# The same arithmetic in another order around the tiles that multiply x by W_in with seven products

## What was changed

The block products and the sums are the same; what differs is by which operations, engines and in which order they are made. T1 is taken from the raw W_in while GpSimd splits it (one subtraction per row of blocks instead of three operations). T2, T3 and T4 follow before the first normalisation, except for the last two operations of T4. VectorE no longer makes T4. Three quarters of W_out are split by ScalarE and VectorE at the end of the attention instead of by GpSimd. The sums of x for the first pair of tiles come before the normalisation of group 1, of which GpSimd does two rows and VectorE one. One turn instead of two stands ahead of the first pair of tiles, one ahead of the second, and six follow the third. ScalarE loads the tables of Sqrt and Exp ahead of their use, and both ScalarE and VectorE have another order of work around the tiles. The first product with W_in waits for the quarters of W_in one by one.

```diff
+        T_SLOT = {T2: 0, T4: 1, T1: 2, T3: 3}
         X_AT = {A11: (0, 0), A12: (0, 1), A21: (1, 0), A22: (1, 1)}
         W_AT = {B11: (0, 0), B12: (0, 1), B21: (1, 0), B22: (1, 1)}
 
-        T_HIGH_AFTER, T_LOW_AFTER = {T1: 6, T2: 10, T3: 16}, {T1: 10, T2: 10, T3: 16}
+        T_HIGH_AFTER, T_LOW_AFTER = {T1: 2, T2: 6, T3: 12, T4: 16}, {T1: 6, T2: 14, T3: 12, T4: 16}
...
-        TURNS_BEFORE = ((KF, KF + 1), (KF + 2,), ())
-        LATE_TURN = KF + 3
+        TURNS_BEFORE = ((KF,), (KF + 1,), ())
+        LATE_TURN = KF + 2
...
-            return 1 if g == 0 else TG - 1 if g >= HALVES else TG
+            return 1 if g == 0 else TG - 1
...
+                if i < KH:
+
+                    pool.tensor_tensor(wt[:, T_SLOT[T1], i, :], win_raw[:, i, 512:1024], win_raw[:, i, 0:512],
+                                       ALU.subtract).then_inc(wt_sums, 1)
+                    pool.wait_ge(wt_sums, i + 1)
                 split(win_raw[:, i, :], win_hi[:, i, :], win_lo[:, i, :], win_hi_done, win_split, i)
...
+            finish_v(7, 0, SUBS)
             finish_win(2)
-            finish_v(7, 0, SUBS)
             finish_win(3)
-            for i in range(KF // 2):
-                split_wout(i)
+            split_wout(0)
...
+            def wt_begin(dst, x, y):
 
                 for i in range(KH):
-                    d = wt[:, T_ORDER.index(dst), i, :]
-                    high, low = (w_part(w, x, i).bitcast(F32) for w in (win_hi, win_lo))
+                    taken = w_part(win_hi, y, i).bitcast(F32) if y in W_AT else wt[:, T_SLOT[y], i, :]
+                    wt_add(dst, i, w_part(win_hi, x, i).bitcast(F32), taken, ALU.subtract)
+
+            def wt_finish(dst, x, y):
+
+                for i in range(KH):
+                    d = wt[:, T_SLOT[dst], i, :]
+                    wt_add(dst, i, d, w_part(win_lo, x, i).bitcast(F32), ALU.add)
                     if y in W_AT:
-                        wt_add(dst, i, high, w_part(win_hi, y, i).bitcast(F32), ALU.subtract)
-                        wt_add(dst, i, d, low, ALU.add)
                         wt_add(dst, i, d, w_part(win_lo, y, i).bitcast(F32), ALU.subtract)
-                    else:
-                        wt_add(dst, i, high, wt[:, T_ORDER.index(y), i, :], ALU.subtract)
-                        wt_add(dst, i, d, low, ALU.add)
 
...
-            pool.wait_ge(kv_in_psum, PAIRS)
             pool.wait_ge(q_in_psum, PAIRS)
-            pool.wait_ge(win_split, KD)
-            wt_sum(T1, B12, B11)
+            wt_begin(T2, B22, T1)
+            wt_finish(T2, B22, T1)
+            wt_begin(T3, B22, B12)
+            wt_finish(T3, B22, B12)
+            wt_begin(T4, B21, T2)
             normalise_rows(0)
-            wt_sum(T2, B22, T1)
-            wt_sum(T3, B22, B12)
-            normalise_rows(1)
+            wt_finish(T4, B21, T2)
             pool.wait_ge(h_in_psum, 4 * TG)
             pool.wait_ge(xlo_ready, HALVES * PAIRS)
-            for t in range(TG):
+            x_sums(0)
+            normalise_rows(1)
+            for t in range(1, TG):
                 x_sums(t)
             normalise_rows(2)
+            normalise_rows(3)
             w2in_blocks(0)
-            normalise_rows(3)
             y_blocks_a(0)
             y_blocks_b(0)
...
+            def wout_high(i):
+                act.wait_ge(wout_loaded[i], 16)
+                act.wait_ge(vmean_ready, 2 + MEANS)
+                act.activation(wout_hi[:, 2 * i:2 * i + 2, :], wout_raw[:, 2 * i:2 * i + 2, :],
+                               ACT.Copy).then_inc(wout_hi_by_act, 1)
...
+                if u == UNITS - 1:
+                    wout_high(1)
+                    wout_high(2)
+                if u == UNITS:
+                    wout_high(3)
...
+            def load_function(f):
+
+                act.activation(spare[:, :], ident[:, 0:1], f)
...
+                    load_function(ACT.Sqrt)
                     high_turned(t.pop(0))
                 h_square(m)
-                if m % TG == TG - 1 and m > TG:
-                    if t:
-                        high_turned(t.pop(0))
-                    deviation(m // TG)
-                for c in t:
-                    high_turned(c)
-                    if c == KF - 2:
-                        wt_high(T1)
-                        wt_high(T2)
+                if m == TG:
+                    wt_high(T1)
+                    wt_high(T2)
+            high_turned(KF // 2)
             wt_high(T3)
+            deviation(1)
+            high_turned(KF // 2 + 1)
             wt_high(T4)
+            xs_high(0, S1)
+            xs_high(0, S2)
+            high_turned(KF // 2 + 2)
+            xs_high(0, S4)
+            xs_high(0, S3)
+            high_turned(KF - 1)
+            load_function(ACT.Exp)
             high_turned(KF)
-            for i in S_ORDER:
-                xs_high(0, i)
+
+            copy_h(0, 0, hu1)
+            copy_h(0, 1, hv5)
+            copy_h(0, 2, hu2)
+            xs_high(1, S1)
+            xs_high(1, S2)
+            xs_high(1, S4)
+            h_exp(2 * TG)
+            xs_high(1, S3)
+            h_exp(2 * TG + 1)
+
+            copy_h(1, 0, hu1)
             high_turned(KF + 1)
-            for t in range(TG):
-                m = 2 * TG + 2 * t
-                copy_h(t, 0, hu1)
-                if t > 0:
-                    h_square(m - 1)
-                copy_h(t, 1, hv5)
-                copy_h(t, 2, hu2)
-                if t + 1 < TG:
-                    xs_high(t + 1, S1)
-                    xs_high(t + 1, S2)
-                    xs_high(t + 1, S4)
-                h_exp(m)
-                if t == 0:
-                    high_turned(KF + 2)
-                if t == TG - 1:
-                    high_turned(LATE_TURN)
-                h_exp(m + 1)
-                h_square(m)
-                if t + 1 < TG:
-                    xs_high(t + 1, S3)
+            copy_h(1, 1, hv5)
+            copy_h(1, 2, hu2)
+            h_square(2 * TG)
+            h_square(2 * TG + 1)
+            xs_high(2, S1)
+            xs_high(2, S2)
+            xs_high(2, S4)
+            h_exp(2 * TG + 2)
+
+            copy_h(2, 0, hu1)
+            xs_high(2, S3)
+            h_exp(2 * TG + 3, (0,))
+            copy_h(2, 1, hv5)
+            copy_h(2, 2, hu2)
+            h_exp(2 * TG + 3, (1,))
+            h_square(2 * TG + 2)
+            h_square(2 * TG + 3)
+            h_exp(2 * TG + 4, (0,))
+            high_turned(LATE_TURN)
+            h_exp(2 * TG + 4, (1,))
+            h_exp(2 * TG + 5, (0,))
             high_turned(LATE_TURN + 1)
-            h_square(4 * TG - 1)
+            h_exp(2 * TG + 5, (1,))
+            h_square(2 * TG + 4)
+            high_turned(LATE_TURN + 2)
+            load_function(ACT.Sqrt)
             deviation(2)
-            high_turned(LATE_TURN + 2)
             high_turned(LATE_TURN + 3)
+            h_square(2 * TG + 5)
+            high_turned(LATE_TURN + 4)
             deviation(3)
-            high_turned(LATE_TURN + 4)
+            high_turned(LATE_TURN + 5)
...
+            def wout_low(i):
+                dve.wait_ge(wout_hi_by_act, i)
+                dve.tensor_tensor(wout_lo[:, 2 * i:2 * i + 2, :], wout_raw[:, 2 * i:2 * i + 2, :],
+                                  wout_hi[:, 2 * i:2 * i + 2, :].bitcast(F32), ALU.subtract).then_inc(wout_split, 1)
...
+                    for i in range(1, KF // 2):
+                        wout_low(i)
...
-            def wt4_sums():
-                dve.wait_ge(win_split, KD)
-                dve.wait_ge(wt_sums, T_HIGH_AFTER[T2])
-                n = 0
-                for x, y, op in ((win_hi, T2, ALU.subtract), (win_lo, T4, ALU.add)):
-                    if y == T4:
-                        dve.wait_ge(wt4_step, KH)
-                    for i in range(KH):
-                        old, part = wt[:, T_ORDER.index(y), i, :], w_part(x, B21, i).bitcast(F32)
-                        dve.tensor_tensor(wt[:, T_ORDER.index(T4), i, :], *((part, old) if y == T2 else (old, part)),
-                                          op).then_inc(wt4_step, 1)
-
             def wt_low(i):
-                n = T_ORDER.index(i)
-                dve.wait_ge(wt_hi_ready, n + 1)
-                if i in (T2, T4):
-                    dve.wait_ge(wt4_step, 2 * KH)
-                if i != T4:
-                    dve.wait_ge(wt_sums, T_LOW_AFTER[i])
+                n = T_SLOT[i]
+                dve.wait_ge(wt_hi_ready, T_ORDER.index(i) + 1)
+                dve.wait_ge(wt_sums, T_LOW_AFTER[i])
...
-                if m % TG == TG - 1 and m > TG:
-                    for c in range(3 if m == 2 * TG - 1 else 1):
-                        if t:
-                            low_turned(t.pop(0))
-                    variance(m // TG)
-                    if t:
-                        low_turned(t.pop(0))
-                    layernorm_factors(m // TG)
-                for c in t:
-                    low_turned(c)
-                    if c == KF - 2:
```

(91 more changed lines are left out.)

## What the kernel has to compute

```python
# attention: batch 2, 8 heads, 768 positions, head_dim 64
k_sum = k.reshape(B, H, nb, 32, D).max(axis=3)
v_sum = v.reshape(B, H, nb, 32, D).mean(axis=3)
scores_l = where(|i - j| < 16, scale * q @ k.T, -1e9)
scores_s = scale * q @ k_sum.T + log(32)
x = softmax(concat(scores_l, scores_s)) @ concat(v, v_sum)   # to 1536 x 512
# first layer, d_ff 1024
h = x @ w_in
solu = h * softmax(h)
ln = (solu - mean) / sqrt(var + 1e-6) * g_ln
x = ln @ w_out                                               # 1536 x 512
# second layer, d_ff 2048
h = x @ w2_in
out = elu(h) @ w2_out                                        # 1536 x 512
```

## The kernel as it stood

| | |
|---|---|
| time, median of three | 505.7 us |
| profiled execution, its own time | 504.82 us |
| its span in the profile | 503.0 us |
| TensorE busy | 481.0 us (96%) |
| VectorE busy | 330.9 us (66%) |
| ScalarE busy | 280.0 us (56%) |
| GpSimd busy | 240.1 us (48%) |
| mean granted TensorE clock | 0.989 |

### Profiler output for the unedited kernel

How to read it: one execution, slowest core, us unless ns; L and a number is a source line. 1 busy time by engine, 2 the same in 40 slices (tenths; PEclk the granted TensorE clock), 3 DMA queues, 4 the chain that set the end, 5 groups by cost and what they waited for, 6 DMA issues and landing times.

```text
span 503.0 us, 8436 instructions
## 1 busy us (share of the span) xinstructions
PE 481.0 (96%) x3120; PEld 414.8 (82%) x3120; DVE 330.9 (66%) x712; ACT 280.0 (56%) x506; POOL 240.1 (48%) x232
## 2 busy tenths in 40 slices
PE   8999899999975979899999999999999999999997
PEld 7666666788964758799998998889989889898885
DVE  3688678188663666846579569887766766676450
ACT  2788787177642766335865535765437653355432
POOL 2799999956694530793007195442133321340000
PEclk9999999999987999999999999999999999999999
DMA  9999992000000004000031221212215122120103
GB/s 216 190 208 216 221 276 107 1 0 1 1 0 1 0 1 159 11 1 1 0 126 42 85 83 44 83 43 83 85 42 192 60 85 83 44 83 1 42 1 125
DMA packets 52092, 38.29 MB, mean 76 GB/s; under 512 B 34140, under 2 KB 44380, under 8 KB 51548
## 3 DMA queue, kind: packets, MB, share of 16 engines
q1 hardware_dynamic: 52052, 37.76, 28.2%
HBM read 34.60 MB, written 3.15 MB: 75 GB/s over the span
## 4 chain that ended last, share of the span: by engine, by line
PE 61%; DVE 4%; ACT 2%; issue 1%; DMA 0%; ACTq 0%; DVEq 0%
PE bank L1696 9%; PE bank L1695 9%; PE bank L1694 9%; PE bank L1678 8%; PE bank L1679 8%; PE bank L1677 8%; PE bank L1649 2%; PE bank L1651 2%; PE bank L1650 2%; PE bank L1728 2%; PE bank L1729 1%; PE bank L1730 1%; PE bank L1635 1%; ACT eh L861 1%; DVE xs_lo L1264 1%
## 5 line engine op out<-in xcount | busy, mean ns | idle before, releaser
L678 POOL TENSOR_TENSOR wraw<-wraw 128x256 f32<-128x256 f32 x64 | 77.2, 1207 | 139.8 <-DMA wraw<-in_w_in 135.8
L1696 PE MATMUL bank<-vhi,g_lo 128*128 128x512 f32 x192 | 76.1, 396 | 0.0
L1679 PE MATMUL bank<-yhi,wlo 128*128 128x384 f32 x224 | 74.9, 334 | 0.0
L1694 PE MATMUL bank<-vhi,g_hi 128*128 128x512 f32 x192 | 74.6, 389 | 0.0
L1695 PE MATMUL bank<-vlo,g_hi 128*128 128x512 f32 x180 | 71.0, 394 | 0.0
L1678 PE MATMUL bank<-ylo,whi 128*128 128x384 f32 x210 | 70.6, 336 | 0.0
L1677 PE MATMUL bank<-yhi,whi 128*128 128x384 f32 x210 | 70.2, 334 | 0.0
L1649 PE MATMUL bank<-lnt_hi,wout_hi 128*128 128x384 f32 x128 | 46.3, 362 | 2.5 <-DVE lnt_lo L1231 2.5
L1302 DVE TENSOR_TENSOR wlo<-wraw,whi 128x896 fp32r<-128x896 f32 x30 | 39.4, 1348 | 11.5 <-ACT whi L913 11.5
L1651 PE MATMUL bank<-lnt_lo,wout_hi 128*128 128x384 f32 x128 | 43.6, 341 | 0.0
L1650 PE MATMUL bank<-lnt_hi,wout_lo 128*128 128x384 f32 x128 | 43.5, 340 | 0.0
(11 more groups left out here) (203 smaller groups left out, 1139.7 us busy)
## 6 DMA issues: line engine op xcount, KB each, us to landing
wraw<-in_w_in SPq DMA_DIRECT2D x32, 256.0 KB, 3.1
vraw<-in_w_out SPq DMA_DIRECT2D x15, 512.0 KB, 3.5
vblocks<-in_v SPq DMA_DIRECT2D x15, 256.0 KB, 5.4
kraw<-in_k SPq DMA_DIRECT2D x16, 192.0 KB, 6.4
qraw<-in_q SPq DMA_DIRECT2D x16, 192.0 KB, 4.4
out<-osb SPq DMA_DIRECT2D x12, 256.0 KB, 2.1
vw<-in_v SPq DMA_DIRECT2D x7, 384.0 KB, 7.0
win_raw<-in_w_in SPq DMA_DIRECT2D x4, 512.0 KB, 5.1
```

The lines of the kernel that those rows point to most:

```text
L678: pool.tensor_tensor(w[:, :, dst, :], w[:, :, x, :], w[:, :, y, :], ALU.subtract).then_inc(w2in_sums, 1)
L1679: last = pe.matmul(dst, wlo[s][:, i, wb, :], yhi[b][:, yb, i, :], start=False, stop=(i == KH - 1), skip_group_check=True)
L1694: pe.matmul(dst, g_hi[:, n % GSLOTS, cols], vhi[s][:, odd, :], start=first, stop=False)
L1696: last = pe.matmul(dst, g_lo[:, n % GSLOTS, cols], vhi[s][:, odd, :], start=False, stop=final)
```

## Measured

The kernel now needs 3.7% less time.

The kernel after takes 486.37 us (median of four, 485.61 to 487.43) against 505.58 us (503.27 to 506.02). The ratio is 0.963, 95% interval 0.9596 to 0.9665: faster by 19.2 us. The two profiled executions took 504.82 and 487.43 us, with spans of 503.0 and 485.6 us, so the traces have 17.4 us to explain.

The account below looks back on a forecast made before the run. TensorE was taken as the bound, held by short waits between its products. Gains of 5.8, 1.6 and 3.8 us gave 11.2 us; 1.5 us of cover and 1.5 us of loss cancelled: 494.5 us, between 488 and 501 us.

Parts of the forecast that it names:

- the largest term: At the first pair of tiles: TensorE's 5.8 us wait for parts of the sums of x was expected gone.
- The rival, the order of the lists: First pair: ScalarE's list order made the 5.8 us wait; swapping it alone should give 497 to 499 us; no chance stated.
- 1.6 of the 2.1 us: TensorE's wait for the normalised rows of group 1: 1.6 of its 2.1 us was expected gone.
- 3.8 us for the clock: Around TensorE's waits: the loss from the lowered clock, about 1.7 and 2.1 us in two 10 us stretches, expected gone.
- the 2.9 us wait for the copies of block products: TensorE's waits at the tiles: 2.9 us, listed within the 13.3 us of waits, without its own term in the sum.
- The term for the sixth turn behind the tiles: Behind the tiles: a sixth turn covers part of the 2.5 us wait for low parts, perhaps 1.5 us.
- The term for the loss: VectorE's first row maxima: delayed by three high and three low parts of W_out, costing about 1.5 us.
- all that the prediction had counted as winnable: In TensorE's stretch around the tiles: waits of 13.3 us plus the clock loss, some 17 us in all.

## Review

### Why the change is worth more than the prediction said

The prediction was 494.5 us, with a range of 488 to 501; the kernel takes 486.4. The direction and the mechanism of the largest term were right, the size was 8 us short, and the range ended 1.6 us too high: the sum gave no term to one wait that it had read.

**The main cause.** The time comes from the place where the tiles of the second batch begin. They are made in pairs, one tile of group 2 and one of group 3, with the seven block products. TensorE stood 5.8 us at the first pair, and ran it partly at 1.2 GHz (a granted clock of 0.81 over the pair), because GpSimd made the sums of x only behind the normalisation of group 1 and the in-order lists of ScalarE and VectorE held other work behind these sums. With the sums made during the turns of group 0 (the transposes of its normalised rows and their products with W_out), the pair takes 9.6 us instead of 17.8: 8.2 of the 17.4 us by which the spans differ. Reordering GpSimd's list alone in the kernel before (the sums for the first pair ahead of the normalisation of group 1, and T2 ahead of that of group 0) gave 10.0 us for this pair and a kernel 6.5 us faster (498.9 against 505.4 us). Putting only the sums back behind the normalisation in the kernel after, with their high and low parts behind turn 8 in the other two lists, gave 14.8 us for the pair and 490.1 us in all.

**The rival, the order of the lists, is part of it.** A single swap in ScalarE's list in the kernel before, the high part of turn 9 ahead of those of the sums, gave 2.8 us: the wait for the first sum fell to 1.7 us, and one of 2.3 us for a copied block product appeared, again behind the last sum. Both causes act in series, and at the first pair early sums make the order harmless (10.0 us with the old lists of ScalarE and VectorE). The Trainium skill, page TensorE: Matmul & The Clock Gate, section "Architectural detail", calls the queues of ScalarE and VectorE strict FIFO. The traces agree: VectorE stood idle 6.66 us ahead of the low part of a turn, with a finished high part of the first sum waiting behind it.

**Step by step.** The prediction added 5.8 us for that wait, 1.6 of the 2.1 us that TensorE stood ahead of turn 8 (the first of group 1, which needs its normalised rows), and 3.8 us for the clock, 11.2 us in all. Measured between landmarks it was 8.2 us for the first pair and 3.9 us between turn 7 and the pair, 12.1 us. This part of the sum held.

The step that failed is the one that left a wait out. The prediction read the 2.9 us wait for the copies of block products among 13.3 us of waits and then gave it no term in its sum. Pairs two and three gained 3.9 us (23.6 us before, 19.7 after). It was the order of ScalarE's and VectorE's work around the tiles: with the old lists of both put back in the kernel after, the pairs took 23.6 us again, the 2.9 us wait returned, and the kernel took 492.5 us. That it was ScalarE's list above all is read off the trace of the kernel before, where it made the exponentials and a square of the last tiles ahead of the first copy of the third pair; the two lists were not put back one by one.

The term for the sixth turn behind the tiles was 1.5 us, and turns 11 to 17 gained 3.2 us. With two turns ahead of the first pair again, these turns took 1.8 us longer and the kernel 487.2 us, so the sixth turn itself was sized well. The old lists cost another 0.9 us in the same turns, which no term had. The remaining 0.5 us has no single owner here.

The term for the loss came out by luck. The prediction charged 1.5 us for splitting W_out on ScalarE and VectorE, and turn 0 does begin 1.4 us later. But no wait shows up for that work. What TensorE waits for is the low part of the last quarter of W_in, 1.4 us. In the kernel before, that part was ready 2.6 us ahead of its use (at 85.7 for 88.3 us). Two subtractions for T1 (1.27 us for one) now stand ahead of it in GpSimd's list and take nearly all of that. In this execution GpSimd also sat idle for a transfer of v, for 1.88 us, against 0.18 us in the run with all three rows of group 1 on GpSimd. The two rows, first of the kernel after, then of that run:

```profile
65.26 5.46 POOL L567 TENSOR_TENSOR vblocks<-vblocks 128x1024 f32<-128x1024 f32 x5 [1.88 <-DMA vblocks<-in_v]
...
64.56 5.47 POOL L567 TENSOR_TENSOR vblocks<-vblocks 128x1024 f32<-128x1024 f32 x5 [0.18 <-DMA vblocks<-in_v]
```

TensorE's wait was 0.2 us in that run, and there was none with two turns ahead of the first pair, where GpSimd did not wait for v at all. In the two runs in which GpSimd waited 1.3 us for v, TensorE waited 1.3 and 1.4 us. So the stretch from the first row product to turn 0, 33.4 us before, took 33.7 to 35.0 us in these five executions, whose lists are the same up to there. The wait came and went with the idle time for v; no run varied that on purpose.

Added up, 0.9 us more than forecast at the first pair and ahead of it, 3.9 us for pairs two and three, and 1.7 us in the late turns, less 0.3 us more loss ahead of turn 7, make the 6.2 us between the 11.2 us of the sum and the 17.4 us between the spans. The other 1.8 us lies between the profiled executions and the medians, which differ by 19.2 us. The lower end of the range, 17.7 us under the kernel before, was about all that the prediction had counted as winnable, 17 us, and held no reserve beyond it.

**What stays open.** Between turn 7 and the first pair the kernel gained 3.9 us, of which 2.1 us is the wait for the normalised rows of group 1 and the rest the clock. Giving GpSimd all three rows of group 1 back changed nothing (486.5 us, and turn 8 still began without a wait). What is left as an explanation was only read off the traces: the three rows took GpSimd 5.46 us before, while VectorE added up T4 (a sum of blocks of W_in), and 4.55 us in that run. They also begin earlier against the turns: 0.8 us ahead of turn 7 before, and 2.7 us ahead of it in that run. Which of the moved operations achieves this was not separated, nor how much of the first pair's gain hangs on the place of T2 and how much on that of the sums of x.

### What to carry to other kernels

Follow a wait through all the in-order lists to the operation that came last, and ask of each list what stands behind it; moving the late producer into an earlier idle stretch freed two other engines here, while reordering one consumer turned a wait of 5.8 us into two of 4.0 us together. Give every wait in the stretch a term in the sum, also those that look like by-products of other engines' order: a forgotten 2.9 us wait was worth 3.9 us. Compare kernels by distances between landmarks of the limiting engine, since busy time hides a lower clock. Look for a cause of a new wait in several executions, as a transfer that comes late in one of them can be part of it, and test a suspected cause by moving that one item alone in both kernels.

### What the runs showed of the hardware

**The length of one wait does not tell whether the clock falls.** The same 2.1 us wait ahead of turn 8 was followed by a lower clock in the kernel before (0.83 over 140 to 150 us) and not with the single swap in ScalarE's list, where the same stretch had 1.00 and the dips came at 150 to 160 and 180 to 190 us instead (0.83 each). The wait of 2.5 us for a copy in the third pair went by at a clock of 1.00 over pairs two and three in the kernel before, and at 0.93 in the two kernels in which only GpSimd's list or only the swap was changed. There the dip cost about 1.5 us, a fifth of the 7.8 us that GpSimd's new list had won at the first pair. After the change the clock is 1.00 in all of these stretches.

**GpSimd and VectorE were slower while both worked on fp32 tiles of 128x1024.** The same GpSimd operations, first of the kernel before, then of the kernel after, there with VectorE's row beside them:

```profile
89.25 1.03 POOL L592 CAST wout_hi<-wout_raw 128x1024 fp32r<-128x1024 f32 x1
90.36 2.39 POOL L594 TENSOR_TENSOR wout_lo<-wout_raw,wout_hi 128x1024 fp32r<-128x1024 f32 x1
```

```profile
89.64 1.91 POOL L595 CAST wout_hi<-wout_raw 128x1024 fp32r<-128x1024 f32 x1
91.64 3.24 POOL L597 TENSOR_TENSOR wout_lo<-wout_raw,wout_hi 128x1024 fp32r<-128x1024 f32 x1
...
87.69 8.28 DVE L1193 TENSOR_TENSOR wout_lo<-wout_raw,wout_hi 128x1024 fp32r<-128x1024 f32 x3 [0.39 <-ACT wout_hi L840]
```

VectorE's subtractions over 1024 columns took 2.76 us on average here (8.28 / 3), and 1.22 us for the same shape at 154.27 us in the kernel before, where GpSimd was idle. GpSimd's cast took 1.91 us instead of 1.03 and its subtraction 3.24 instead of 2.39. A subtraction that GpSimd had begun 0.5 us ahead of VectorE's first took 2.37 us, no longer than the one before it (2.35 us). The Trainium skill, page SBUF — State Buffer, section "Who interferes with whom", says that a VectorE instruction with two SBUF inputs contends with a GpSimd instruction that reads SBUF. The trace agrees in direction and shows both engines longer; no run varied this overlap alone. It cost nothing at this place, as TensorE had rows to multiply.
